# Linear attention into two dense layers: order of weight splitting in the first three steps, and where the sigmoid table is loaded

## The edit

On ScalarE the high half of piece 3 moves to behind the last level of the third step, that of piece 4 to behind the first step's transpose, that of piece 5 to behind the first sigmoid. A sigmoid of one column, written to a buffer that is overwritten later, is put first. On VectorE one part of piece 3 stands behind the second step's transpose and two behind the third's, where two stood ahead of the third's and two behind the state update; the parts of piece 4 all go to the tile. On GpSimd the parts of pieces 6 to 8 stand at slots 2 to 5 and 9 to 14 rather than 3 to 7 and 10 to 14.

```diff
 # ScalarE
-            high_after = {(LVL, 1, 2): (0,), (TRX, 1, 0): (3, 4), (TRX, 2, 0): (5,)}
+            high_after = {(LVL, 1, 2): (0,), (LVL, 2, 5): (3,), (TRX, 0, 0): (4,)}
+            act.wait_ge(step_in[0], 16)
+            nc.scalar.activation(Kn[0:R, 0, 0:1], A[0][0:R, 0, 0:1], ACT.Sigmoid)
             spread_heads(0, 0, 0)
...
             group(0, 0, "gate", 0)
+            high_raw1(5)
             group(0, 0, "value", 0)
...
 # VectorE
-            parts_after = {(YOUT, 2, 0): ((3, 0), (3, 1)), (STATE, 2, 0): ((3, 2), (4, 0))}
+            parts_after = {(TRX, 1, 0): ((3, 0),), (TRX, 2, 0): ((3, 1), (3, 2))}
...
-            parts = [(4, 1), (4, 2)] + [(5, k) for k in range(THIRD)]
+            parts = [(4, k) for k in range(KD)] + [(5, k) for k in range(THIRD)]
             tile(0, 0, between={at: (lambda n=n, k=k: low_part1(n, k)) for at, (n, k) in enumerate(parts)})
...
 # GpSimd
-            tile(0, 0, between={at: (lambda n=n, k=k: low_part1(n, k)) for at, (n, k) in zip((3, 4, 5, 6, 7, 10, 11, 12, 13, 14), parts)})
+            tile(0, 0, between={at: (lambda n=n, k=k: low_part1(n, k)) for at, (n, k) in zip((2, 3, 4, 5, 9, 10, 11, 12, 13, 14), parts)})
```

## What the kernel has to compute

```python
for t in range(S):                       # attention: a decaying state per head
    state = alpha[:, :, t, :, None] * state + np.einsum('bhd,bhe->bhde', k[:, :, t], v[:, :, t])
    y[:, :, t] = np.einsum('bhd,bhde->bhe', q[:, :, t], state)
...
gate = 1.0 / (1.0 + np.exp(-(x @ w_gate)))        # x: 3072 x 384, w_gate, w_val: 384 x 1536
x = gate * (x @ w_val) @ w_out                    # w_out: 1536 x 384
...
for e in range(4):                                # w1: 384 x 1024, w2: 1024 x 384
    out += p[:, e:e + 1] * (np.maximum(x @ w1[e], 0.0) @ w2[e])
```

## Baseline

| what | value |
|---|---|
| time, median of 3 runs | 1379.41 us (1378.56 to 1380.49) |
| profiled execution: its time, its span | 1379.49 us, 1377.7 us |
| busy share of the span: PE, DVE, ACT, POOL | 98%, 63%, 54%, 70% |
| PE busy from 45 to 50, and from 50 to 55 us | 0.90 and 2.42 of 5 us |
| granted clock from 50 to 55, and from 60 to 70 us | 0.50 and 1.00 of full speed |
| last transpose of y of the three steps on PE | starts at 45.23, 0.52 us |
| high copy of the third step's y on ACT | starts at 48.18, 0.47 us |
| load of the sigmoid table on ACT | starts at 55.88, 1.28 us |

### Profiler output for the unedited kernel

One profiled execution on the slowest core, in us unless ns is written; L12 is line 12 of the kernel. 1 busy time (PEld: TensorE's weight loads), 2 busy tenths in 40 slices (PEclk: granted clock), 3 DMA queues, 4 the chain that ended last, 5 costly groups with the idle time before them and its releaser, 6 DMA issues.

```text
span 1377.7 us, 33143 instructions
## 1 busy us (share of the span) xinstructions
PE 1346.9 (98%) x12816; PEld 1244.9 (90%) x12816; DVE 863.0 (63%) x1359; ACT 740.1 (54%) x1503; POOL 963.8 (70%) x924
## 2 busy tenths in 40 slices
PE   6799999999999999999999999999999999999999
PEld 5688999999999998998999999999989999999998
DVE  8776755656574756243666666666766666666666
ACT  5555645555464554345555555555755555555552
POOL 4675554645464557378889888987897777777772
PEclk8899999999999999999999999999999999999999
DMA  9413131322122212001101010101031111101001
GB/s 327 124 56 111 56 111 56 99 69 91 62 71 89 77 56 91 13 12 58 46 24 46 24 43 26 38 30 39 30 105 34 35 35 32 38 24 45 23 11 69
DMA packets 42424, 83.72 MB, mean 61 GB/s; under 512 B 5824, under 2 KB 31168, under 8 KB 42304
## 3 DMA queue, kind: packets, MB, share of 16 engines
q1 hardware_dynamic: 42304, 82.01, 18.6%
HBM read 77.28 MB, written 4.72 MB: 60 GB/s over the span
## 4 chain that ended last, share of the span: by engine, by line
PE 73%; POOL 9%; issue 8%; DMA 5%; DVE 3%; ACT 1%; SPq 1%; POOLq 0%; ACTq 0%; DVEq 0%
PE PS L921 29%; PE PS L910 24%; PE PS L816 11%; PE PS L826 6%; DMA V<-in_v 4%; POOL row L1580 2%; POOL TOT L1563 2%; POOL row L1573 1%; POOL y_near L1586 1%; PE PS L753 1%; POOL row L1570 1%; POOL hs1l L1603 1%; POOL hs0l L1603 1%; PE PS L782 1%; PE PS L786 1%
## 5 line engine op out<-in xcount | busy, mean ns | idle before, releaser
L1519 DVE SCALAR_TENSOR_TENSOR acc<-PS,prob,acc 128x384 f32<-128x384 f32 x360 | 221.9, 616 | 209.5 <-PE PS L921 209.5
L1016 ACT ACTIVATE QX<-KQ 48x256 f32<-48x256 f32 x288 | 120.7, 419 | 109.6 <-DVE KQ L1243 85.5
L1145 ACT ACTIVATE mixed<-PS 128x512 f32<-128x512 f32 x192 | 112.6, 589 | 89.9 <-PE PS L910 89.1
L1243 DVE TENSOR_TENSOR KQ<-KQ,TOT 112x512 f32<-112x512 f32 (+1 forms) x126 | 121.4, 985 | 32.6 <-PE PS L765 14.4
L1365 DVE TENSOR_TENSOR hid<-PS,hid 128x384 f32<-128x384 f32 x96 | 53.5, 558 | 122.7 <-PE PS L816 114.7
L1173 ACT ACTIVATE mixed<-mixed 128x512 f32<-128x512 f32 x192 | 118.3, 616 | 0.0
L1603 POOL TENSOR_TENSOR hs0l<-hid,hs0h 128x384 fp32r<-128x384 f32 x48 | 54.5, 1134 | 82.4 <-ACT hs0h L1035 82.4
L1603 POOL TENSOR_TENSOR hs1l<-hid,hs1h 128x384 fp32r<-128x384 f32 x48 | 57.5, 1197 | 70.6 <-ACT hs1h L1035 70.4
L1172 ACT ACTIVATE H_1h<-mixed 128x512 fp32r<-128x512 f32 x32 | 20.3, 634 | 130.4 <-DVE mixed L1493 130.4
L1570 POOL TENSOR_TENSOR row<-row 128x384 f32<-128x384 f32 x24 | 25.3, 1056 | 77.4 <-DMA V<-in_v 77.4
L1031 ACT ACTIVATE hid<-PS 128x384 f32<-128x384 f32 x96 | 47.2, 491 | 55.3 <-PE PS L816 52.9
(11 more groups left out here) (535 smaller groups left out, 5011.4 us busy)
## 6 DMA issues: line engine op xcount, KB each, us to landing
row<-in_rows SPq DMA_DIRECT2D x24, 768.0 KB, 4.3
KQ<-in_qka SPq DMA_DIRECT2D x24, 672.0 KB, 4.8
rawA<-in_w SPq DMA_DIRECT2D x32, 384.0 KB, 3.1
rawB<-in_w SPq DMA_DIRECT2D x32, 384.0 KB, 3.2
V<-in_v SPq DMA_DIRECT2D x24, 384.0 KB, 5.0
out_y<-acc SPq DMA_DIRECT2D x24, 192.0 KB, 2.7
raw<-in_w_gate SPq DMA_DIRECT2D x3, 768.0 KB, 14.5
raw<-in_w_val SPq DMA_DIRECT2D x3, 768.0 KB, 12.4
```

The costliest lines, as they stand in the source:

```text
L1016: done = nc.scalar.activation(QX[p][rows, :, g, :].rearrange("d a (n t) -> d a n t", t=2 << level), right, ACT.Copy)
L1145: nc.scalar.activation(mixed[:, COPIED[g], :], PS[:, hidden_banks[HIDDEN[g]], :], ACT.Copy).then_inc(copied, 1)
L1243: dve.tensor_tensor(x, x, y, ALU.mult).then_inc(kq_ready[p], 1)
L1519: dve.scalar_tensor_tensor(out=to, in0=result, scalar=weight, in1=to, op0=ALU.mult, op1=ALU.add).then_inc(acc_ready, 1)
```

## Timing with the edit

The kernel needs nearly the same time, 0.32% less.

| | before | after |
|---|---|---|
| time, median of 17 runs | 1379.33 us (1376.47 to 1381.69) | 1374.87 us (1371.81 to 1377.62) |
| ratio, 95% interval | | 0.9968 [0.9961, 0.9976] |
| profiled execution: its time, its span | 1379.49 us, 1377.7 us | 1373.4 us, 1371.5 us |

The change makes the kernel faster by 4.46 us in the medians. The predicted time was 1375.0 us, with a range of 1372.6 to 1377.5.

The account below looks back on a forecast made before the run. The prediction took TensorE (98% busy) to bound the kernel from the first tile's products on. Savings of 3.7 us at the gate and 0.7 us at the next stage gave 4.4 us, hence 1375.0 us, range 1372.6 to 1377.5.

Parts of the forecast that it names:

- The gate would start at 48.9: First tile, third step's end: first gate product starts at 48.9 instead of 52.58 us, saving 3.7 us.
- the 2.28 I took by halving a merged row of two: VectorE, ahead of the third step's low half: one weight part beside GpSimd costs half of 4.56 us, 2.28 us.
- That start would carry over to the end: After the first gate product: the whole gain, summed at 4.4 us, is kept because TensorE bounds what follows.
- The other two parts: VectorE, under the gate and state products: two weight parts end near 53.3 us, before the gated product at about 55.5.
- The table load of 1.28 us: ScalarE, under the value products: the load is already hidden, so removing its 1.28 us brings nearly nothing.
- Freeing the preparation of the fifth step from GpSimd's parts: TensorE's 2.42 us wait at 80.82 us: moving a GpSimd part earlier only partly frees the preparation, gaining 0.7 us.
- 0.6 expected: VectorE's level scaling ahead of TensorE's wait at 80.82 us: about 0.6 us instead of 1.71 beside a GpSimd part.
- The sum: Whole kernel: 3.7 us at the gate plus 0.7 us at the next stage, 4.4 us saved.
- the clock may fall as before: TensorE's waits at both places: still some 2.5 us idle each, so the clock may fall; no gain counted.

## Review

### Why the prediction was right

The main cause of the measured 4.46 us: VectorE no longer stands still. In the kernel before it waited 1.85 us for the first high half of the weight piece that it splits, and 4.23 us for the product that updates the state, which TensorE could only make behind a gate product that waited for VectorE itself. With the high half made before the transposes, and with the parts put between and behind the low halves of y, both waits are gone, and the fourth step's first product comes 5.1 us sooner (12.65 instead of 17.77 us behind the last transpose of the third step). VectorE's waits and that product move together: when, in the kernel before, matmuls of ones in TensorE's wait (their result is read by nobody) kept it at full clock, VectorE waited 1.73 us less and the product came 1.68 us sooner. Of the three edits it is the order on ScalarE and VectorE that counts: with that alone, and the table load and GpSimd's slots as before, the kernel took 1375.74 us against 1379.39, and its gate products and its products of the fourth and fifth step started within 0.1 us of where they do in the changed kernel.

- The gate would start at 48.9 instead of 52.58 us, 3.7 sooner. It started at 48.04, 4.3 us sooner counted from the transpose. The part ahead of it cost 1.73 us and not the 2.28 I took by halving a merged row of two. That row doesn't hold two equal parts but one of 0.73 and one of 3.91 us, for a part ends some 0.55 us behind the GpSimd instruction that it falls beside: with GpSimd made to wait it took 0.68 us, and a lone part beside GpSimd's subtraction took 3.49 us and ended 0.55 us behind it. That the real price lay near the half is luck: this part fell beside a short copy.
- That start would carry over to the end, since TensorE bounds what follows. It carried over, but not by itself. With no part between the low halves the gate started another 1.24 us sooner, and TensorE's second gate product and the fourth step's first product stayed where they were, for they wait for VectorE, which is busy without a gap from 45.22 to 56.61 us. The change was worth what it took from VectorE's idle time (1.85 and 4.23 us, of which 0.34 came back), less the 0.7 us that the parts ahead of the fourth step's preparation now last longer (three in 6.63 us, before four in 5.93): 5.04 us, where 5.12 was measured. My 3.7 us came out near 5.1 because the gate's delay and VectorE's idle time were one loop, of which I had priced only one side.
- The other two parts would end near 53.3 us, ahead of the gated product (gate times value, on VectorE) at about 55.5. They ended at 52.72, and the gated product began at 53.96, right behind the state's update. It held, but only just, and what I called slack was the new bound.
- The table load of 1.28 us would bring nearly nothing. With the load put back the starts of TensorE's products moved by under 0.1 us, and the time was 1375.15 us.
- Freeing the preparation of the fifth step from GpSimd's parts would bring 0.7 us. It brought nothing: from the fourth step's first product to the fifth's it took 18.13 us instead of 17.82, 0.3 more. GpSimd comes to its parts when other work lets it, and its fourth part still ran beside VectorE's scaling of the level (1.31 us instead of 1.71, with 0.6 expected); VectorE also has one part more in that stretch. With GpSimd's new slots alone the kernel took 1379.08 us against 1379.39.
- The sum was 3.7 + 0.7 = 4.4 us; by the starts of the fourth and fifth step's products it was 5.1 - 0.3 = 4.8, and in medians 4.46. Two terms were missized in opposite directions, so the sum is better than its parts, and that is luck.
- The prediction left out what a shorter wait of TensorE does later in the kernel: it said that the clock may fall as before, and gave it no gain. In the kernel before, keeping TensorE busy through its 6.44 us wait, with nothing else changed, took 5.2 us off the time (1375.48 against 1380.71), as much as the whole change, though the fourth and the fifth step's first products came only 1.7 us sooner. The clock is one candidate; the mean granted clock of an execution is 0.993 before and 0.994 after, in the medians. Another is that TensorE stands still for 1.4 to 2.1 us, without a release in the trace, near 107 us or near 545 us in some executions. The profile of the kernel before has one such pause (1.70 us), the first of the changed kernel none, its second two (3.2 us together), and all with the busy TensorE none. So of the 6.1 us between the first two profiles 1.7 are that pause. How much of the median gain comes by either way isn't separated; that all the gain at those products is kept to the end is not shown.

### What to carry to other kernels

Where one engine's wait and another's feed each other, count the idle time of the engine that is last in the loop, and ask what will be in its queue without a gap after the change; the first thing to start sooner isn't always what sets the end. A VectorE subtraction with both inputs in SBUF costs the rest of the GpSimd instruction it falls beside, so look at the end of that instruction and not at a mean of merged rows. And a wait of TensorE of 2 us or more is worth a trial of a few idle matmuls inside it: here two groups of 8 gave 3.2 us, though it isn't shown by what, and one group of 8 ended as low on another chip (1371.87 against 1371.42 us).

### What the runs showed of the hardware that was not expected

- Waits of 2.1 to 2.2 us were followed by a fall of the granted clock from 2.4 to 1.2 GHz in some executions and not in others of the same code: the changed kernel ran at 0.79 from 50 to 55 us, while with only GpSimd's slots put back, TensorE's code the same and its wait 2.16 us, it stayed at 1.00. The Trainium skill (TensorE: Matmul & The Clock Gate, "The HAM clock gate") calls the number of matmuls at the lower clock run-variable for one and the same kernel. The traces agree in so far as 0.79 and 1.00 stand behind the same TensorE code; two profiles of the changed kernel itself had 0.79 and 0.80.
- The matmuls of ones took off more than sooner starts up to the fifth step explain: 3.2 us for two groups of 8 in the changed kernel, and the spread of the times fell from 5.4 us (six runs) to 1.8 us (five runs).
- TensorE stood for 1.5 to 2.1 us inside a product group at 107 to 113 us in seven of the ten profiles without matmuls of ones, in the changed one in one profile of two, with no release in the trace; four of the ten have a pause of 1.4 to 1.7 us near 545 us. The four profiles with matmuls of ones have neither. A profile with both pauses and the clock at full speed from 40 to 90 us took 1375.90 us; one with neither pause took 1372.43 us although its clock fell to 0.82 and 0.66. What makes them wasn't tried.
